# ScalarE in place of VectorE for the seventh level's score copy and for the normalisation, in a fused linear-attention and two-network kernel

## The chip, the cores and the metric

The kernel runs on one core of one Trainium2 chip. The metric is the device time of the whole kernel in microseconds (us), and the time of a kernel is the median of its runs. Engines are named as in the profile: PE is TensorE's matmul stream and PEld its weight loads, DVE is VectorE, ACT is ScalarE, POOL is GpSimd, SP is SyncE, which here only issues DMAs.

## The reference, cut to what matters

Four batches of eight heads go through a recurrence over 768 steps with a state of 48 x 48 per head; its output becomes rows of 384 numbers, which two networks then process.

```python
for t in range(S):                       # B, H, S, D = 4, 8, 768, 48
    cur = einsum('bhd,bhe->bhde', u * k[t], v[t])
    y[t] = einsum('bhd,bhde->bhe', r[t], state + cur)
    state = w[t][..., None] * state + einsum('bhd,bhe->bhde', k[t], v[t])
x = y as (3072, 384)
xn = x / sqrt(mean(x * x, -1) + 1e-6) * rms_g
x = (silu(xn @ w_gate) * (xn @ w_val)) @ w_out             # 384 -> 1536 -> 384
out = max(x @ w1, x @ w2, x @ w3) @ w_out2                 # 384 -> 768 -> 384
```

## The kernel before, in words

**Tiles, duos, levels.** The 768 steps are six tiles of 128 steps; in each, the four batches are handled as two duos of two batches (`j` = 0 and 1). For a duo, `duo_steps` runs seven levels. A level joins blocks of 1, 2, 4, ... 64 steps: POOL rescales the keys (`rescale`, L1172), DVE rescales the queries (`rescale_r`, L918; at the seventh level L913 into `rD`), PE computes the scores between the two halves of every block (`scores`, L502, into `ps_sc`), and DVE takes them from PSUM into the score matrix `A` (`take_scores`) and multiplies the decays (`double_blocks`, L931). At levels two to six taking is a masked copy (L944); at the seventh it is a plain copy of 64 partitions by 512 numbers (L952), 24 times in all. ACT copies the unscaled left half of the queries into `rD` there (`copy_r_left`, L714). The first tile has no earlier state, and so neither the L913 nor the L714 work.

**The tail of a duo.** PE transposes the keys (`k_token_major`, L539) once a batch's last scores have been taken and POOL's last rescale is done. ACT copies them back (`k_back`, L733). PE multiplies state and scores with values into `ps_desk` (`attended`, L521 and L526) and updates the state (L548). DVE adds the step's own term (L987, L958, L994), adds PSUM's result to `xn` (`add_y`, L1000), and updates the state (L1012, L1028; in the first tile a copy, L1026). ACT sums the squares of each row (`squares`, L722) and makes the mean (L725), POOL raises it to the power -1/2 (`inverse_rms`, L1186), and DVE multiplies `xn` by that (`normalise`, L1034, 128 x 384 numbers, 24 times). When all four batches are normalised, PE transposes `xn` (`x_transposed`, L563), ACT and DVE split it into two parts (`x_hi` L740, `x_lo` L1046), and the first network may begin on it.

**The order.** There is no scheduler: every engine runs its own list in program order. The first network on the tile before is cut in 36 parts, `part(n, p)`, put into the slots of `duo_steps` of the current tile: part 3f computes gate f on PE (sigmoid on ACT, L702), part 3f+1 value f (two products on DVE, L887 and L890), part 3f+2 the output of f-1 on PE, and of f the split into `h_hi` (ACT, L706) and `h_lo` (POOL, L1145). Networks of tile 0 are halved (256 columns): the first two batches are worked on beside tile 0's second duo, the other two beside tile 1, so the network has 256 columns there and 512 from tile 2 on. In tile 0 the network's weights are also split, in pieces, by ACT (`weight_piece`, L691) and DVE (L875, L877); the sixth piece stands in slot 13, after the seventh level. Tiles 2 to 4 are a loop. After the attention a last first-network pass and the six tiles of the second network follow.

**What waits for the two moved operations.** PE's L539 and L526 wait for the copies of the seventh level; PE's L563 waits for the normalisation, and POOL's next power for the normalisation before it.

Of the kernel before, what the change touches and what calls it, by code (L numbers as in the profile page):

```python
# [39 lines left out]
P = 128  # L40
# [5 lines left out]
def rwkv_moe_kernel(nc, rc, kc, wc, r, k, v, u, g_w1, v_w1, o_w1, rms_g, w1, w2, w3, o_w2, out):  # L46
# [9 lines left out]
    STEPS = DUOS * LEVELS * 2  # L56
    SCORES = DUOS * (LEVELS - 1) * 2
    PASSES = TILES + 1
    assert S == TILES * T and H == 2 * PAIRS and rc.shape[3] == PAD
# [4 lines left out]
    with ExitStack() as ctx:  # L64
# [111 lines left out]
        scores_done = sem("scores_done")  # L176
        scores_used = sem("scores_used")
        state_decayed = sem("state_decayed")
# [47 lines left out]
        def score(duo, level, j):  # L226
            return (duo * (LEVELS - 1) + level - 1) * 2 + j

        def first_tile(a):

            return isinstance(a, int) and a == 0
# [247 lines left out]
        def _(pe):  # L479
# [8 lines left out]
            def scores(a, duo, level, j):  # L488
                if level == 0:
                    return  # L490
                h = 1 << level
                after(pe, r_scaled, a, STEPS, r_nth(a, duo, level - 1, j))
                after(pe, k_scaled, a, STEPS, k_nth(a, duo, level - 1, j))
                if level == 1 and duo and last_tile(a):
                    after(pe, scores_used, a, SCORES, score(duo - 1, LEVELS - 1, j) + 1)
                elif level == 1:
                    after(pe, u_taken, a, B, 2 * duo + j - 1)
                else:
                    after(pe, scores_used, a, SCORES, score(duo, level, j) - 1)
                for q in range(PAIRS):  # L500
                    rights = rB[j][:, :, q, :].rearrange("p o (n two h) -> p o n two h", two=2, h=h)[:, :, :, 1, :]
                    last = mm(ps_sc[:, j, q * T:(q + 1) * T], kT[2 * duo + j][:, q, :], rights, start=True, stop=True)  # L502
                last.then_inc(scores_done, 1)

            def attended(a, duo, j):
# [7 lines left out]
                if not first_tile(a):  # L513
                    after(pe, r_scaled, a, STEPS, r_nth(a, duo, LEVELS - 1, j))
                    after(pe, r_odd_scaled, a - 1, B, b + 1)
                    after(pe, r_left_copied, a - 1, 2 * B, 2 * b + 2)
                after(pe, scores_used, a, SCORES, score(duo, LEVELS - 1, j) + 1)
                after(pe, v_in[j], a, 16 * DUOS, 16 * (duo + 1))
# [11 lines left out]
            def k_token_major(a, duo, j):  # L530
                if last_tile(a):
                    return
                after(pe, scores_used, a, SCORES, score(duo, LEVELS - 1, j) + 1)
                if isinstance(a, int) and a == duo == j == 0:
# [142 lines left out]
        def _(act):  # L677
# [30 lines left out]
            def copy_r_left(a, duo, j):  # L708
# [4 lines left out]
                for o, rows in enumerate(HEAD_ROWS):  # L713
                    nc.scalar.activation(rD[j][rows, :, 0:T // 2], rB[j][rows, o, :, 0:T // 2], ACT.Copy  # L714
                                         ).then_inc(r_left_copied, 1)

            def squares(a, duo, j):
                b = 2 * duo + j
# [32 lines left out]
            def duo_steps(a, duo, slot):  # L751
                for level in range(LEVELS):
                    for j in range(2):
                        if level == LEVELS - 1:
                            copy_r_left(a, duo, j)
                        slot(2 * level + j)
                k_back(a, duo, 0)
                k_back(a, duo, 1)
                slot(TAIL_AT)
                squares(a, duo, 0)  # L760
                slot(TAIL_AT + 1)
                squares(a, duo, 1)
                slot(TAIL_AT + 2)
                slot(TAIL_AT + 3)
# [100 lines left out]
        def _(dve):  # L865
# [67 lines left out]
            def take_scores(a, duo, level, j):  # L933


                if level == 0:
                    return
                h = 1 << level
                n = T // (2 * h)
                dst, src = A[:, j, :, :, :], ps_sc[:, j, :]  # L940
                if level < LEVELS - 1:
                    dst = dst.rearrange("p q o (n two h) -> p (q o) n two h", two=2, h=h)[:, :, :, 1, :]
                    every_head = mask[:, level, :].rearrange("p (o n h) -> p o n h", o=1, h=h)
                    nc.vector.copy_predicated(dst, every_head.broadcast_to([P, H, n, h]),  # L944
                                              src.rearrange("p (g n h) -> p g n h", g=H, h=h)
                                              ).then_inc(scores_used, 1)
                else:

                    rows = slice(0, h)
                    if first_tile(a):  # L950
                        after(dve, scores_done, a, SCORES, score(duo, level, j) + 1)
                    nc.vector.tensor_copy(dst[rows, :, :, h:T].rearrange("p q o h -> p (q o) h"),  # L952
                                          src[rows, :].rearrange("p (m h) -> p m h", h=h)
                                          ).then_inc(scores_used, 1)

# [74 lines left out]

            def normalise(a, duo, j):
                b = 2 * duo + j
                after(dve, rstd_done, a, B, b + 1)
                nc.vector.tensor_scalar(xn[:, b, :], xn[:, b, :], rstd[:, j:j + 1], None, ALU.mult  # L1034
                                        ).then_inc(xn_done, 1)

            def split_x2_lo(i):
# [11 lines left out]
            def duo_steps(a, duo, slot):  # L1049
# [15 lines left out]
                add_to_state(a, duo, 0)  # L1065
                normalise(a, duo, 0)
                own_term(a, duo, 1)
# [3 lines left out]
                slot(TAIL_AT + 2)  # L1071
                normalise(a, duo, 1)
                add_to_state(a, duo, 1)
# [208 lines left out]
```

## Time and profile before

| what | value |
|---|---|
| median of 3 runs | 1035.41 us (1034.87 to 1040.9) |
| profiled execution, span from first to last instruction | 1033.2 us |
| PE busy, share of the span | 994.7 us, 96% |
| DVE busy | 631.9 us, 61% |
| POOL busy | 389.0 us, 38% |
| ACT busy | 246.1 us, 24% |
| mean granted TensorE clock | 0.985 of full speed |

The page gives the profiled execution's span; the median of the runs is 2.2 us above it, and no separate time of that execution is shown. Times in the rows are microseconds from the span's start. A busy PE is not a PE at its peak, since matmuls are pipelined and their ends are modelled.

### The profile page before, as it was taken

The numbers are of one execution on the slowest core, as the hardware profiler recorded it, in microseconds if no ns is written. First come the engines' busy times: TensorE is split into PE (matmuls) and PEld (weight loads), VectorE is DVE, ScalarE is ACT, GpSimd is POOL, SyncE is SP. The second block draws the span as 40 slices with busy tenths as digits, with TensorE's granted clock in tenths as the row PEclk, the third lists the DMA queues.
The fourth block names the chain that finished last, engine by engine and source line by source line (L and its number), as shares of the span: only waits on it lengthen the run. The fifth ranks groups of instructions, "written<-read, shape, count | busy, mean of one in ns | idle before, by whom it ended". The sixth has DMA issues, their size and how long they took to land.

```text
span 1033.2 us, 16322 instructions
## 1 busy us (share of the span) xinstructions
PE 994.7 (96%) x5680; PEld 880.2 (85%) x5680; DVE 631.9 (61%) x1047; ACT 246.1 (24%) x488; POOL 389.0 (38%) x396
## 2 busy tenths in 40 slices
PE   5788989999999999999999999999999999999998
PEld 4677989888888888888888888888888888888988
DVE  7878699978786887778887878444331312121221
ACT  2233322222122121322122222333331212121211
POOL 5423465545563545444554545221020201011111
PEclk9689999999999999999999999999999999999999
DMA  6523212303021221204030310211301010101000
GB/s 202 172 89 107 78 61 64 112 13 124 32 78 46 90 62 44 78 1 141 12 100 23 111 44 4 93 46 53 116 1 62 1 61 13 48 15 46 23 8 31
DMA packets 36217, 64.61 MB, mean 63 GB/s; under 512 B 4928, under 2 KB 22720, under 8 KB 36160
## 3 DMA queue, kind: packets, MB, share of 16 engines
q1 hardware_dynamic: 30288, 52.12, 15.4%
q10 hardware_dynamic: 5872, 11.80, 3.6%
q8 instruction: 27, 0.44, 0.2%
q14 instruction: 30, 0.25, 0.1%
HBM read 54.46 MB, written 9.44 MB: 62 GB/s over the span
## 4 chain that ended last, share of the span: by engine, by line
PE 86%; DVE 8%; issue 4%; POOL 1%; ACT 1%; DMA 0%; SPq 0%; DVEq 0%; POOLq 0%
PE ps_sc L502 9%; PE ps_acc L484 8%; PE ps_acc L486 8%; PE ps_acc L485 8%; PE ps_gate L484 6%; PE ps_gate L486 6%; PE ps_val L484 6%; PE ps_val L486 6%; PE ps_gate L485 6%; PE ps_val L485 6%; PE ps_desk L526 4%; PE ps_sc L486 2%; PE ps_sc L484 2%; PE ps_sc L485 2%; DVE rB L918 2%
## 5 line engine op out<-in xcount | busy, mean ns | idle before, releaser
L1172 POOL TENSOR_TENSOR kT<-kT,wT 128x256 f32<-128x256 f32 x164 | 163.2, 995 | 169.2 <-PE ps_sc L502 121.3
L502 PEld LDWEIGHTS ps_sc<-rB,kT 128*128 128x128 f32 x1152 | 152.9, 198 | 30.2 <-DVE rB L918 18.3
L502 PE MATMUL ps_sc<-rB,kT 128*128 128x128 f32 x1152 | 159.3, 284 | 19.6 <-DVE rB L918 9.8
L918 DVE TENSOR_TENSOR rB<-rB,wT 128x512 f32<-128x512 f32 x144 | 122.5, 856 | 43.3 <-PE ps_sc L502 33.7
L1145 POOL TENSOR_TENSOR h_lo<-act_h,h_hi 128x512 fp32r<-128x512 f32 (+1 forms) x83 | 100.0, 1205 | 118.9 <-ACT h_hi L706 115.9
L1240 POOL TENSOR_TENSOR h_lo<-h2f,h_hi 128x512 fp32r<-128x512 f32 x36 | 46.3, 1286 | 247.5 <-ACT h_hi L856 247.5
L484 PE MATMUL ps_gate<-x_hi,wg_hi 128*128 128x512 f32 (+1 forms) x252 | 97.3, 386 | 8.4 <-DVE act_h L887 6.6
L944 DVE COPY_PREDICATED A<-mask,ps_sc 128x512 f32<-128x512 uint8 x120 | 99.8, 832 | 0.0
L706 ACT ACTIVATE h_hi<-act_h 128x512 fp32r<-128x512 f32 (+1 forms) x84 | 47.9, 571 | 213.9 <-DVE act_h L890 213.7
L484 PE MATMUL ps_acc<-h_hi,wo_hi 128*128 128x512 f32 (+1 forms) x252 | 95.7, 380 | 0.5 <-POOL h_lo L1145 0.3
L484 PE MATMUL ps_val<-x_hi,wv_hi 128*128 128x512 f32 (+1 forms) x252 | 96.2, 382 | 0.0
L702 ACT ACTIVATE act_h<-ps_gate 128x512 f32<-128x512 f32 (+1 forms) x84 | 45.0, 536 | 213.7 <-PE ps_gate L486 213.6
L486 PE MATMUL ps_gate<-x_hi,wg_lo 128*128 128x512 f32 (+1 forms) x252 | 92.1, 365 | 0.0
L486 PE MATMUL ps_val<-x_hi,wv_lo 128*128 128x512 f32 (+1 forms) x252 | 91.7, 364 | 0.0
L485 PE MATMUL ps_gate<-x_lo,wg_hi 128*128 128x512 f32 (+1 forms) x252 | 91.6, 363 | 0.0
L485 PE MATMUL ps_val<-x_lo,wv_hi 128*128 128x512 f32 (+1 forms) x252 | 91.2, 362 | 0.0
L486 PE MATMUL ps_acc<-h_hi,wo_lo 128*128 128x512 f32 (+1 forms) x252 | 90.9, 361 | 0.0
L485 PE MATMUL ps_acc<-h_lo,wo_hi 128*128 128x512 f32 (+1 forms) x252 | 90.5, 359 | 0.0
L1121 DVE TENSOR_TENSOR h2f<-h2f,ps_val 128x512 f32<-128x512 f32 x18 | 12.4, 688 | 106.2 <-PE ps_val L486 106.2
L887 DVE TENSOR_TENSOR act_h<-act_h,ps_gate 128x512 f32<-128x512 f32 (+1 forms) x84 | 50.6, 603 | 35.5 <-ACT act_h L702 35.3
L890 DVE TENSOR_TENSOR act_h<-act_h,ps_val 128x512 f32<-128x512 f32 (+1 forms) x84 | 51.3, 611 | 32.7 <-PE ps_val L486 30.3
L484 PE MATMUL ps_acc<-x_hi,w_hi 128*128 128x512 f32 x162 | 63.0, 389 | 0.0
(135 smaller groups left out, 1971.5 us busy)
## 6 DMA issues: line engine op xcount, KB each, us to landing
kT<-in_k_channels SPq DMA_DIRECT2D x24, 256.0 KB, 3.4
wT<-in_w_channels SPq DMA_DIRECT2D x24, 256.0 KB, 4.1
rB<-in_r_channels SPq DMA_DIRECT2D x48, 128.0 KB, 2.6
kL<-in_k_tokens SPq DMA_DIRECT2D x24, 192.0 KB, 2.4
rL<-in_r_tokens SPq DMA_DIRECT2D x24, 192.0 KB, 2.5
vL<-in_v_tokens SPq DMA_DIRECT2D x24, 192.0 KB, 2.4
x_scratch<-x1s SPq DMA_DIRECT2D x6, 768.0 KB, 4.3
xn<-x_scratch SPq DMA_DIRECT2D x6, 768.0 KB, 4.2
```

The source lines that it names most:

```text
L484: mm(dst, lhs[0], rhs[0], start=start, stop=False)
L485: mm(dst, lhs[0], rhs[1], start=False, stop=False)
L486: return mm(dst, lhs[1], rhs[0], start=False, stop=stop)
L502: last = mm(ps_sc[:, j, q * T:(q + 1) * T], kT[2 * duo + j][:, q, :], rights, start=True, stop=True)
L706: nc.scalar.activation(h_hi[:, f % 2, toks], act_h[:, f % 2, toks], ACT.Copy).then_inc(h_hi_done, 1)
L887: tt(hidden, hidden, ps_gate[:, toks], ALU.mult).then_inc(gate_used, 1)
L890: tt(hidden, hidden, ps_val[:, toks], ALU.mult).then_inc(val_used, 1)
L918: tt(rights, rights, decay, ALU.mult).then_inc(r_scaled, 1)
L944: nc.vector.copy_predicated(dst, every_head.broadcast_to([P, H, n, h]), src.rearrange("p (g n h) -> p g n h", g=H, h=h)).then_inc(scores_u ...
L1145: tt(h_lo[:, f % 2, toks], act_h[:, f % 2, toks], h_hi[:, f % 2, toks].bitcast(F32), ALU.subtract).then_inc(h_lo_done, 1)
L1172: tt(half(kT[b][:, :, :], h, 0), half(kT[b][:, :, :], h, 0), block_decay(b, h, 1), ALU.mult).then_inc(k_scaled, 1)
L1240: tt(h2_lo[:, f, :], h2f[:, f % 2, :], h2_hi[:, f, :].bitcast(F32), ALU.subtract).then_inc(h2_lo_done, 1)
```

## The change

The seventh level's score copy leaves DVE's `take_scores` and becomes ACT's `take_top_scores`, ahead of `copy_r_left` in the same slot. `normalise` leaves DVE and becomes an ACT activation with the scale `rstd` per partition, behind `squares` of the same batch; ACT waits there for POOL's power. The semaphore `scores_used` is split into `masked_taken` (DVE) and `top_taken` (ACT), and PE's waits follow. Cut to its core:

```diff
-    after(pe, scores_used, a, SCORES, score(duo, LEVELS - 1, j) + 1)     # attended
+    after(pe, top_taken, a, B, b + 1)
...
-    after(pe, scores_used, a, SCORES, score(duo, LEVELS - 1, j) + 1)     # k_token_major
+    after(pe, top_taken, a, B, 2 * duo + j + 1)
...
+            def take_top_scores(a, duo, j):
+                h = T // 2
+                after(act, scores_done, a, SCORES, score(duo, LEVELS - 1, j) + 1)
+                if isinstance(a, int) and a == duo == j == 0:
+                    act.wait_ge(a_zeroed, 2)
+                nc.scalar.activation(A[0:h, j, :, :, h:T].rearrange("p q o h -> p (q o) h"),
+                                     ps_sc[0:h, j, :].rearrange("p (m h) -> p m h", h=h), ACT.Copy
+                                     ).then_inc(top_taken, 1)
+
+            def normalise(a, duo, j):
+                b = 2 * duo + j
+                after(act, rstd_done, a, B, b + 1)
+                nc.scalar.activation(xn[:, b, :], xn[:, b, :], ACT.Copy, scale=rstd[:, j:j + 1]
+                                     ).then_inc(xn_done, 1)
...
                         if level == LEVELS - 1:
+                            take_top_scores(a, duo, j)
                             copy_r_left(a, duo, j)
...
                 squares(a, duo, 0)
+                normalise(a, duo, 0)
                 slot(TAIL_AT + 1)
                 squares(a, duo, 1)
+                normalise(a, duo, 1)
...
-                    nc.vector.tensor_copy(dst[rows, :, :, h:T].rearrange("p q o h -> p (q o) h"),
-                                          src[rows, :].rearrange("p (m h) -> p m h", h=h)
-                                          ).then_inc(scores_used, 1)
...
-            def normalise(a, duo, j):
-                b = 2 * duo + j
-                after(dve, rstd_done, a, B, b + 1)
-                nc.vector.tensor_scalar(xn[:, b, :], xn[:, b, :], rstd[:, j:j + 1], None, ALU.mult
-                                        ).then_inc(xn_done, 1)
...
-                normalise(a, duo, 0)          # DVE's duo_steps, after add_to_state(0)
...
-                normalise(a, duo, 1)          # DVE's duo_steps, after slot TAIL_AT + 2
```

ACT's list in the first duo of the first tile, before the change, from the DMA that loads the seventh weight piece to that piece's own split (`wv_hi` is the sixth piece, `wo_hi` the seventh):

```order
L683 DMA x1s<-in_moe_w_out 128x2x384
L691 ACTIVATE wv_hi<-xn,gcol 128x768
L683 DMA x1s<-in_moe_w_out 128x2x384
L733 ACTIVATE kT<-ps_sc 128x512 x2
L691 ACTIVATE wo_hi<-x1s 128x768
```

And the same place with the change (line numbers are those of the changed file):

```order
L688 DMA x1s<-in_moe_w_out 128x2x384
L727 ACTIVATE A<-ps_sc 64x8x64 x2
L696 ACTIVATE wv_hi<-xn,gcol 128x768
L688 DMA x1s<-in_moe_w_out 128x2x384
L753 ACTIVATE kT<-ps_sc 128x512 x2
```

The two score copies now stand ahead of the sixth weight piece (`wv_hi`), which had nothing of the attention in front of it.

DVE's list in tile 1, at the seventh level of a duo, before the change (`rD` is the scaled right half of the queries, `wT` the decays, `act_h` the network's hidden part):

```order
L913 TENSOR_TENSOR rD<-rB,wT 64x4x64
L952 COPY A<-ps_sc 64x8x64
L913 TENSOR_TENSOR rD<-rB,wT 64x4x64
L952 COPY A<-ps_sc 64x8x64
L931 TENSOR_TENSOR wT<-wT 128x4
L887 TENSOR_TENSOR act_h<-act_h,ps_gate 128x256
```

And with the change:

```order
L936 TENSOR_TENSOR rD<-rB,wT 64x4x64 x2
L954 TENSOR_TENSOR wT<-wT 128x4
L910 TENSOR_TENSOR act_h<-act_h,ps_gate 128x256
L913 TENSOR_TENSOR act_h<-act_h,ps_val 128x256
L954 TENSOR_TENSOR wT<-wT 128x4
```

The two copies are gone from between the rescales of the queries and the products of the network.

ACT's list over the same duo of tile 1 with the change, from the last `h_hi` of the levels to the second batch's normalisation:

```order
L711 ACTIVATE h_hi<-act_h 128x256
L727 ACTIVATE A<-ps_sc 64x8x64
L719 ACTIVATE rD<-rB 64x4x64 x2
L707 ACTIVATE act_h<-ps_gate 128x256
L727 ACTIVATE A<-ps_sc 64x8x64
L719 ACTIVATE rD<-rB 64x4x64 x2
L753 ACTIVATE kT<-ps_sc 128x512 x2
L711 ACTIVATE h_hi<-act_h 128x256
L742 ACTIVATE junk,ss<-xn 128x384
L745 ACTIVATE ms<-ss 128x1
L734 ACTIVATE xn<-xn,rstd 128x384
L707 ACTIVATE act_h<-ps_gate 128x256
```

Before the change this list had the same rows without the two `A` copies and without `xn<-xn,rstd`; what stood behind them stays in its order.

## Rows read from the trace of the kernel before

**Rows 1.** By stretch: length, busy PE, PEld, DVE, ACT, POOL (counts), PEclk, DMA share, GB/s.

```profile
125.00:166.00 41.00, 38.37 (x327) 37.65 (x326) 37.94 (x76) 10.00 (x27) 22.57 (x27) 1.00 0.22 71
...
216.00:730.00 514.00, 514.00 (x2927) 446.07 (x2926) 383.20 (x628) 123.89 (x243) 240.60 (x229) 1.00 0.19 61
```

**Rows 2.** Who PE waited for: us in total, times, longest us.

```profile
PE ps_gate L484 <- DVE act_h L887: 6.6, 7, 1.3
PE ps_sc L539 <- DVE A L952: 5.5, 5, 2.1
PE ps_gate L563 <- DVE xn L1034: 1.5, 1, 1.5
```

**Rows 3.** Timeline, first duo of tile 1: start, us, engine, line [idle before].

```profile
150.04 0.86 ACT L714 ACTIVATE rD<-rB 64x256 f32<-64x256 f32 x2 [0.56 <-PE ps_sc L502]
151.45 0.82 POOL L1172 TENSOR_TENSOR kT<-kT,wT 128x256 f32<-128x256 f32 x1
151.71 0.83 DVE L913 TENSOR_TENSOR rD<-rB,wT 64x256 f32<-64x256 f32 x1
152.47 0.67 DVE L952 COPY A<-ps_sc 64x512 f32<-64x512 f32 x1
153.20 0.66 PE L539 MATMUL ps_sc<-ident,kT 128*128 128x128 f32 x4 [2.12 <-DVE A L952]
154.13 0.66 PE L539 MATMUL ps_sc<-ident,kT 128*128 128x128 f32 x4 [0.28 <-DVE A L952]
165.25 0.42 DVE L890 TENSOR_TENSOR act_h<-act_h,ps_val 128x256 f32<-128x256 f32 x1 [1.10 <-PE ps_val L486]
```

**Rows 4.** Costliest groups, shapes apart: busy us, mean ns of one, idle before.

```profile
L952 DVE COPY A<-ps_sc 64x512 f32<-64x512 f32 x24 | 16.1, 674 | 0.4 <-PE ps_sc L502 0.4
L1034 DVE TENSOR_SCALAR xn<-xn,rstd 128x384 f32<-128x384 f32 x24 | 11.0, 460 | 6.6 <-POOL rstd L1186 6.2
L749 ACT ACTIVATE x1s<-ps_acc 128x512 f32<-128x512 f32 x15 | 7.9, 599 | 7.3 <-PE ps_acc L486 7.3
L691 ACT ACTIVATE wo_hi<-x1s 128x768 fp32r<-128x768 f32 x5 | 4.2, 834 | 0.0
L691 ACT ACTIVATE wg_hi<-x1s,gcol 128x768 fp32r<-128x768 f32 x4 | 3.7, 929 | 3.0 <-DMA x1s<-in_moe_w_gate 3.0
```

**Rows 5.** Timeline, first duo of tile 0, from its last weight pieces to the normalisation.

```profile
30.49 0.94 ACT L691 ACTIVATE wv_hi<-xn,gcol 128x768 fp32r<-128x768 f32 x1 [3.12 <-DVE wv_lo L877]
...
38.29 1.37 POOL L1172 TENSOR_TENSOR kT<-kT,wT 128x256 f32<-128x256 f32 x1 [0.84 <-PE ps_sc L502]
38.87 2.03 PE L539 MATMUL ps_sc<-ident,kT 128*128 128x128 f32 x8 [0.75 <-DVE A L952]
39.33 1.14 DVE L877 SCALAR_TENSOR_TENSOR wv_lo<-xn,gcol,wv_hi 128x768 fp32r<-128x768 f32 x1
...
41.37 0.55 DVE L987 TENSOR_REDUCE diag<-prod 128x8 f32<-128x384 f32 x1 [0.90 <-POOL prod L1159]
...
51.51 0.98 DVE L1034 TENSOR_SCALAR xn<-xn,rstd 128x384 f32<-128x384 f32 x1 [1.55 <-POOL rstd L1186]
```

**Rows 6.** Timeline, end of tile 0, from the last power to PE's last wait.

```profile
119.80 0.40 ACT L706 ACTIVATE h_hi<-act_h 128x256 fp32r<-128x256 f32 x1
119.97 0.55 POOL L1186 TENSOR_TENSOR rstd<-ms,minus_half 128x1 f32<-128x1 f32 x1 [5.37 <-ACT ms L725]
120.49 0.74 POOL L1145 TENSOR_TENSOR h_lo<-act_h,h_hi 128x256 fp32r<-128x256 f32 x1
121.98 0.28 PE L484 MATMUL ps_acc<-h_hi,wo_hi 128*128 128x256 f32 x1
124.30 0.39 PE L484 MATMUL ps_acc<-h_hi,wo_hi 128*128 128x256 f32 x1 [0.32 <-POOL h_lo L1145]
```

**Rows 7.** Timeline of ACT at the end of tile 2's first duo.

```profile
264.57 0.63 ACT L706 ACTIVATE h_hi<-act_h 128x512 fp32r<-128x512 f32 x1 [2.43 <-DVE act_h L890]
```

**Rows 8.** Busy time by stretch, after a wait of tile 0's second duo (columns as above).

```profile
101.40:105.90 4.50, 4.50 (x25) 4.50 (x26) 3.41 (x8) 0.82 (x3) 2.64 (x3) 0.62 0.12 28
```

More of the change, by code:

```diff
@@ L57, in rwkv_moe_kernel @@
     SCORES = DUOS * (LEVELS - 1) * 2
+    MASKED_SCORES = DUOS * (LEVELS - 2) * 2
     PASSES = TILES + 1
@@ L176, in rwkv_moe_kernel @@
         scores_done = sem("scores_done")
-        scores_used = sem("scores_used")
+        masked_taken = sem("masked_taken")
+        top_taken = sem("top_taken")
         state_decayed = sem("state_decayed")
@@ L227, in score, with masked @@
             return (duo * (LEVELS - 1) + level - 1) * 2 + j
+        def masked(duo, level, j):
+            return (duo * (LEVELS - 2) + level - 1) * 2 + j
         def first_tile(a):
@@ L494, in scores @@
                 if level == 1 and duo and last_tile(a):
-                    after(pe, scores_used, a, SCORES, score(duo - 1, LEVELS - 1, j) + 1)
+                    after(pe, top_taken, a, B, 2 * (duo - 1) + j + 1)
                 elif level == 1:
@@ L498, in scores @@
                 else:
-                    after(pe, scores_used, a, SCORES, score(duo, level, j) - 1)
+                    after(pe, masked_taken, a, MASKED_SCORES, masked(duo, level - 1, j) + 1)
                 for q in range(PAIRS):
@@ L933, in take_scores @@
             def take_scores(a, duo, level, j):
-                if level == 0:
+                if level in (0, LEVELS - 1):
                     return
@@ L939, in take_scores @@
                 n = T // (2 * h)
[L940 to L945, printed above, removed]
-                                              ).then_inc(scores_used, 1)
[L947 to L951, printed above, removed]
-                    nc.vector.tensor_copy(dst[rows, :, :, h:T].rearrange("p q o h -> p (q o) h"),
-                                          src[rows, :].rearrange("p (m h) -> p m h", h=h)
-                                          ).then_inc(scores_used, 1)
+                dst = A[:, j, :, :, :].rearrange("p q o (n two h) -> p (q o) n two h", two=2, h=h)[:, :, :, 1, :]
+                every_head = mask[:, level, :].rearrange("p (o n h) -> p o n h", o=1, h=h)
+                nc.vector.copy_predicated(dst, every_head.broadcast_to([P, H, n, h]),
+                                          ps_sc[:, j, :].rearrange("p (g n h) -> p g n h", g=H, h=h)
+                                          ).then_inc(masked_taken, 1)
             def times_sums(out, values, sums):
```

## The prediction

> **What bounds the kernel now.** I read the busy times by stretch first, then PE's waits, then the timeline where a wait stands. From 216 to 730 us PE is busy in 514.00 of 514.00 us at the full granted clock (1.00, the level of 2.4 GHz), and DVE in 383.20 of them [rows 1]. There the time is PE's own, and an instruction taken from DVE gives nothing. Before that it is otherwise: in the 41 us of tile 1's first duo PE is busy 38.37 us and DVE 37.94 us [rows 1]; both are nearly full, and PE stops where DVE is late. Of PE's waits over the whole span three bear on the change [rows 2]: 5.5 us for the seventh level's copy (L952), 1.5 us for the normalisation (L1034), both of which the change takes off DVE, and 6.6 us in seven waits for a network product on DVE (L887), which it leaves. The longest wait for L952 is 2.12 us, followed by 0.28 us, in tile 1 [rows 3]; the second duo of tile 1 shows the same two. One of 0.75 us is in tile 0 [rows 5]. So the gain is to be looked for in the first 216 us, and what is gained there shifts the rest as a whole.
>
> **What one instruction costs.** DVE loses 24 copies at 674 ns (16.1 us) and 24 normalisations at 460 ns (11.0 us) [rows 4], 27.1 us of busy time, nearly all of it beside a PE that doesn't wait. ScalarE's copy of 512 numbers from PSUM takes 599 ns; I use 0.60 us for the score copy, whose 64 partitions are 512 numbers long. For the normalisation no row has the shape. Between 512 numbers (599 ns) and 768 (834 ns) a number costs 0.92 ns, so 384 would take 0.48 us; with a scale per partition the 768 take 929 ns, 95 ns more [rows 4]; together 0.58 us. Its bounds are 0.48 us (scale free) and 0.93 us (the 768 row).
>
> The Trainium skill ("ScalarE: Activation LUTs", Rules for kernel authors) advises against this change: copies and products by a constant belong on VectorE, which can be faster per element. The rows agree for the normalisation (0.46 against an estimated 0.58 us) and not for the copy (0.67 against 0.60 us); over 24 of each that is 1 us of engine time, and it enters the sum only where ScalarE itself is waited for.
>
> **Tile 1, the main term.** In the first duo PE's transposes start at 153.20 and 154.13 us, each behind an L952 on DVE, which itself stands behind L913 at 151.71 us [rows 3]. With the change the copy waits for the scores alone. The second batch's scores are done just before 150.04 us, when ACT leaves its wait for them [rows 3]; ACT's copy then ends about 150.65 us. What is late next is POOL: its last rescale of the second batch runs from 151.45 for 0.82 us, to 152.27 us [rows 3]. So the second transposes can begin about 152.35 instead of 154.13 us: PE gains 1.78 us. PE then needs L913, done at 152.54 us, while its transposes run until about 153.0 us: hidden. DVE is two copies ahead (two intervals of about 0.6 us), so it can follow; at the end of the duo it waited 1.10 us for PE's value matmuls anyway (L890 at 165.25 us [rows 3]), so DVE moves there with PE, and the normalisation behind that wait (some 0.3 us to the next start) goes too. I take 1.8 us per duo, 3.6 us for the two duos of tile 1. Bounds: 2.4 us per duo, all of 2.12 + 0.28 us; and 1.2 us if POOL's rescale takes the 1.37 us that another of its kind took [rows 5].
>
> **Tile 0, first duo.** PE's wait of 0.75 us before L539 at 38.87 us [rows 5] goes for the first batch. The second batch's transposes need POOL's rescale, 38.29 + 1.37 = 39.66 us [rows 5], about where they ran. If POOL keeps that time the gain is near 0; if DVE's copies beside it had stretched it towards 0.82 us [rows 3], it is 0.55 us. I take 0.4 us, since DVE will stand idle there. A cost lies beside it. ACT's sixth weight piece ran at 30.49 us and now stands behind both copies, so it runs at about 38.8 to 39.75 us; DVE's half of it started at 39.33 us and now starts at about 39.8 us, ending by 40.95 us. The own term behind it waited 0.90 us for POOL, until 41.37 us [rows 5]; that cover takes the delay, with 0.4 us to spare. Without the cover it would cost up to 0.5 us. At the end of the duo DVE's normalisation took 0.98 us on the way to PE's transposes [rows 5]; ScalarE's 0.58 us makes that 0.4 us shorter. Tile 0's first duo: 0.8 us, between 0.0 (cover gone and POOL unchanged) and 1.3 us.
>
> The Trainium skill ("SBUF — State Buffer", Who interferes with whom) says that a copy or scalar multiply on VectorE can hold the port pair that it shares with GpSimd for a whole instruction, and the other then waits. The row of the 0.98 us normalisation, twice the 460 ns mean [rows 4, 5], is what such a wait would look like, with no proof here; by that rule POOL's rescales beside the old copies would be shorter too, and the sum 0.5 us larger.
>
> **Tile 0, second duo.** Nothing moves until its seventh level, and PE doesn't wait for the copies there. At its end ScalarE's in-order list costs something: POOL's power runs from 119.97 to 120.52 us, so the normalisation on ACT ends about 121.2 us, and `h_hi`, which ran at 119.80 us, comes behind it; with its 0.40 us and POOL's 0.74 us for `h_lo` the split is ready about 122.4 us, and PE wanted it at 121.98 us [rows 6]: 0.4 us. Later PE waited 0.32 us anyway, for the next `h_lo`, at 124.30 us [rows 6], and that absorbs most. Cost 0.1 us, between -0.3 us (if DVE, free of its normalisation, makes the products earlier) and 0.5 us.
>
> **Tiles 2 to 5.** ACT has the room. Its tightest place is `h_hi` behind the second normalisation, where it sat idle for 2.43 us [rows 7]; the added wait for POOL's 0.55 us power [rows 6], some 0.2 us of handing over and the 0.58 us make 1.35 us. Cost 0, gain 0. If the cover were gone, `h_lo` would be late by the excess, in each of the 10 duos with such a slot at most.
>
> **Sum.** 3.6 + 0.8 - 0.1 = 4.3 us off the span of 1033.2 us, so 1028.9 us; with the 2.2 us that lie between this span and the median of the runs, 1031.1 us.
>
> **Rivals.**
> A: the removed wait is replaced by POOL. Tile 1's second rescale is the next to arrive, by only 1.8 us, and POOL's times vary (0.82 and 1.37 us [rows 3, 5]). Then 2 x 1.2 us remain in tile 1, nothing in tile 0's first duo and -0.4 us at its end: 2.0 us, 1033.4 us. If ScalarE's copies came no earlier than DVE's, the change would do nothing: 1035.4 us. Against that stands ACT's own row at 150.04 us, 2.4 us ahead of the first L952 [rows 3].
> B: more than I count. All of PE's waits for L952 in tile 1 go (4.8 us), tile 0 gives 1.3 us, and the stretch from 101.40 to 105.90 us, in which the granted clock is 0.62 of full speed [rows 8], doesn't come back: 4.5 x 0.38 = 1.7 us. 7.8 us: 1027.6 us. Ahead of that stretch stands the last of the seven waits for L887, which the change doesn't remove, so the last part is unlikely.
> C, slower: the clock. In tile 0's second duo PE stops seven times for L887, and only after the last does the clock fall, to a mean of 0.62 over 4.5 us between the levels of 1.2 and 2.4 GHz [rows 2, 8]. The waits stay, but their place in time moves by the 0.8 us of tile 0. If the clock fell after more of them, each fall would cost 1.7 us by that row; the third uses up the gain of 4.3 us (5.1 us), and with four the time is 1031.1 + 6.8 = 1037.9 us. With six it is 1041.3 us. For it: the clock does fall here without any change; against: six of the seven waits had no such fall.
>
> **How the numbers follow.** The forecast has a chance of 0.62, A 0.2, B 0.09, C 0.09. The range takes A whole, nearly all of B and the near half of C: 1028.0 to 1036.5 us. A measurement of this kernel tells about 1% from no change, 10.4 us: faster by more than that would be below 1025.1 us, beyond B, 0.03; slower would be above 1045.8 us, beyond six falls, 0.02; within 1%: 0.95.
>
> **What would show it.** PE's wait for the seventh level's copy gone from its list, L539 of tile 1 following POOL's rescale; tile 1's two duos shorter by some 1.8 us each; DVE's busy time lower by about 27 us and ACT's higher by about 28 us; PE busy in all of the stretch of 514 us, only earlier. I am wrong if tile 1's duos stay as long as they were, if PE begins to wait for ACT after 216 us, or if the span moves by more than PE's waits before 216 us allow.

## The result and the profile after

The changed kernel's median is 1029.43 us (9 runs, 1028.76 to 1031.72), beside 1035.44 us for the kernel before in the same comparison (9 runs, 1034.38 to 1041.67). The ratio is 0.9923, with a 95% interval of 0.9904 to 0.9942: 0.8% faster. The medians lie 6.0 us apart and the two profiled spans 5.4 us (1033.2 and 1027.8 us); the ratio says more, about 8 us, since it weighs all runs and those before reach up to 1041.7 us. The forecast of 1031.1 us is 1.7 us too high; its 4.3 us of gain were too few, and, as the runs below show, were also put in the wrong places.

The page of the profile after, its line of busy times (share of the span, instructions):

```profile
PE 987.8 (96%) x5680; PEld 873.3 (85%) x5680; DVE 609.9 (59%) x999; ACT 273.3 (27%) x536; POOL 390.7 (38%) x396
```

DVE is 22.0 us less busy and ACT 27.2 us more. The two moved groups, shapes apart (busy us, mean ns of one, idle before), answer to [rows 4]:

```profile
L734 ACT ACTIVATE xn<-xn,rstd 128x384 f32<-128x384 f32 x24 | 14.8, 616 | 15.9 <-POOL rstd L1190 15.9
L727 ACT ACTIVATE A<-ps_sc 64x512 f32<-64x512 f32 x24 | 14.2, 592 | 30.8 <-PE ps_sc L507 30.6
```

DVE gave up 27.1 us of instructions and got only 22.0 us back, so others of its instructions became longer; tile 1 shows which. Who PE waits for now (us in total, times, longest us), the rows that answer to [rows 2]:

```profile
PE ps_gate L489 <- DVE act_h L910: 7.1, 7, 1.8
PE ps_desk L531 <- DVE xn L1012: 2.1, 1, 2.1
PE ps_sc L544 <- POOL kT L1176: 1.8, 2, 0.9
PE ps_gate L568 <- ACT xn L734: 1.4, 1, 1.4
PE ps_desk L526 <- DVE xn L1012: 1.2, 2, 0.6
```

The wait for the seventh level's copy (5.5 us before) is gone. In its place stand POOL's last rescale, 0.9 us per duo of tile 1, and `add_y` (L1012) on DVE, 0.6 us per duo there and 2.1 us in tile 0. The seven waits for the network's product stayed (7.1 us, 6.6 before).

The first duo of tile 1 after (start, us, engine, line, idle before), with the wait that ends tile 1's part in the last row; it answers to [rows 3]:

```profile
147.34 0.60 PE L544 MATMUL ps_sc<-ident,kT 128*128 128x128 f32 x4
147.89 0.82 POOL L1176 TENSOR_TENSOR kT<-kT,wT 128x256 f32<-128x256 f32 x1
148.15 1.60 DVE L936 TENSOR_TENSOR rD<-rB,wT 64x256 f32<-64x256 f32 x2
148.85 0.63 PE L544 MATMUL ps_sc<-ident,kT 128*128 128x128 f32 x4 [0.91 <-POOL kT L1176]
149.54 1.06 POOL L1163 TENSOR_TENSOR prod<-prod,ub 128x384 f32<-128x384 f32 x1
149.67 0.95 DVE L954 TENSOR_TENSOR wT<-wT 128x4 f32<-128x4 f32 x1
150.55 0.40 DVE L910 TENSOR_TENSOR act_h<-act_h,ps_gate 128x256 f32<-128x256 f32 x1
154.10 0.55 DVE L1012 TENSOR_TENSOR xn<-xn,ps_desk 128x384 f32<-128x384 f32 x1
154.71 1.13 PE L526 MATMUL ps_desk<-state,rD 128*128 128x96 f32 x8 [0.61 <-DVE xn L1012]
...
206.06 0.49 PE L489 MATMUL ps_gate<-x_hi,wg_hi 128*128 128x512 f32 x1 [0.86 <-DVE x_lo L1052]
```

And rows of the same timeline before that are not among [rows 3]:

```profile
153.07 0.40 DVE L913 TENSOR_TENSOR rD<-rB,wT 64x256 f32<-64x256 f32 x1
154.00 0.35 DVE L931 TENSOR_TENSOR wT<-wT 128x4 f32<-128x4 f32 x1
154.28 0.40 DVE L887 TENSOR_TENSOR act_h<-act_h,ps_gate 128x256 f32<-128x256 f32 x1
157.83 0.55 DVE L1000 TENSOR_TENSOR xn<-xn,ps_desk 128x384 f32<-128x384 f32 x1
159.24 1.06 PE L521 MATMUL ps_desk<-state,rD 128*128 128x96 f32 x8
...
211.46 0.49 PE L484 MATMUL ps_gate<-x_hi,wg_hi 128*128 128x512 f32 x1 [0.86 <-DVE x_lo L1046]
```

Count from the moment PE comes to the key transposes: 153.20 - 2.12 = 151.08 us before [rows 3], 147.34 us after. The second batch's transposes begin 3.05 us later before and 1.51 us later after: 1.54 us gained, close to the forecast 1.8. But PE's attention of the second batch begins 8.16 us later before and 7.37 us after: only 0.79 us is left. The reason is DVE. Its first network product starts 3.20 us behind PE's arrival before and 3.21 us after, and `add_y` ends at 7.30 and 7.31 us: **two copies fewer, and DVE is no earlier.** The two rescales of the queries took 0.83 + 0.40 us [rows 3 and above] and take 1.60 us, and the small product of decays took 0.35 and takes 0.95 us.

The Trainium skill ("SBUF — State Buffer", Who interferes with whom) says that an instruction on VectorE with two inputs in SBUF contends with a GpSimd instruction that reads SBUF, and that one with at most one SBUF input, outside its two-port modes, does not. The rows are in line with it: the removed copies read PSUM alone, and what now stands in their place reads SBUF twice while POOL runs its own rescales and products; the 0.95 us of L954 end at 150.62 us, with POOL's product that began at 149.54 us and took 1.06. No run here takes POOL's work away, so the cause of the longer instructions is argued, not shown.

From PE's arrival at tile 1's first key transposes to the wait on `x_lo` it is 211.46 - 151.08 = 60.38 us before and 206.06 - 147.34 = 58.72 us after: tile 1 gave 1.7 us, 0.8 per duo. From there to the end both take 821.7 us (1033.2 - 211.46; 1027.8 - 206.06): what comes behind tile 1 gave nothing, as forecast. The other 3.7 us of these two profiles lie in tile 0. Its timeline after, answering to [rows 5] and [rows 6]:

```profile
38.81 0.62 POOL L1176 TENSOR_TENSOR kT<-kT,wT 128x256 f32<-128x256 f32 x1 [0.85 <-PE ps_sc L507]
...
40.13 1.20 DVE L900 SCALAR_TENSOR_TENSOR wv_lo<-xn,gcol,wv_hi 128x768 fp32r<-128x768 f32 x1 [1.40 <-ACT wv_hi L696]
40.33 1.88 PE L531 MATMUL ps_desk<-vL,A 128*128 128x48 f32 x16
...
45.26 2.09 PE L531 MATMUL ps_desk<-vL,A 128*128 128x48 f32 x16 [2.12 <-DVE xn L1012]
...
46.76 0.61 ACT L734 ACTIVATE xn<-xn,rstd 128x384 f32<-128x384 f32 x1 [0.67 <-POOL rstd L1190]
...
116.93 0.62 ACT L734 ACTIVATE xn<-xn,rstd 128x384 f32<-128x384 f32 x1 [0.67 <-POOL rstd L1190]
...
118.72 0.39 PE L489 MATMUL ps_acc<-h_hi,wo_hi 128*128 128x256 f32 x1 [0.21 <-POOL h_lo L1149]
```

And PE's two rows of that duo before, which are not among [rows 5]:

```profile
40.68 3.49 PE L526 MATMUL ps_desk<-vL,A 128*128 128x48 f32 x16
...
45.75 3.54 PE L526 MATMUL ps_desk<-vL,A 128*128 128x48 f32 x16
```

POOL's rescale of the first duo fell from 1.37 to 0.62 us and the normalisation from 0.98 to 0.61 us. The first is not shown to be the copies' doing: the kernel before itself, in two later profiles, took 0.62 and 0.70 us for that rescale, and in tile 0's second duo, at 106.39 us, it took 0.62 us beside a copy. The sixth weight piece, behind the copies on ACT, made DVE wait 1.40 us. The new stall at the tile's end is 0.21 us. And the clock: the stretch that had a granted clock of 0.62 [rows 8] is at full clock in this run (length, busy PE, PEld, DVE, ACT, POOL with counts, PEclk, DMA share, GB/s):

```profile
98.00:106.00 8.00, 6.77 (x59) 6.73 (x58) 4.57 (x12) 3.35 (x8) 5.58 (x7) 1.00 0.34 116
...
150.00:165.00 15.00, 14.39 (x124) 14.13 (x123) 13.11 (x25) 4.47 (x13) 7.84 (x9) 1.00 0.36 109
...
196.00:202.00 6.00, 6.00 (x54) 6.00 (x54) 4.47 (x11) 2.67 (x9) 1.10 (x2) 1.00 0.41 124
```

Two questions were left: how much of the gain is the clock's, and why the kernel before spreads over 7 us when the changed one does not.

### The profile page after: what moved, and what is told of

Read it like the earlier page. It is cut to its first block, busy times and chain, and to the rows that moved or that the text cites. A ratio compares the mean times of both kernels' runs of the same rounds, so it can differ in the third digit from the quotient of the medians.

```text
span 1027.8 us, 16311 instructions
## 1 busy us (share of the span) xinstructions
PE 987.8 (96%) x5680; PEld 873.3 (85%) x5680; DVE 609.9 (59%) x999; ACT 273.3 (27%) x536; POOL 390.7 (38%) x396
## 4 chain that ended last, share of the span: by engine, by line
PE 86%; DVE 8%; issue 3%; ACT 1%; POOL 1%; DMA 1%; SPq 0%; DVEq 0%; POOLq 0%; ACTq 0%
PE ps_sc L507 10%; PE ps_acc L489 8%; PE ps_acc L491 8%; PE ps_acc L490 8%; PE ps_gate L489 6%; PE ps_val L489 6%; PE ps_val L491 6%; PE ps_gate L491 6%; PE ps_val L490 6%; PE ps_gate L490 6%; PE ps_desk L531 3%; PE ps_sc L491 2%; PE ps_sc L489 2%; PE ps_sc L490 2%; DVE A L964 2%
## 5 line engine op out<-in xcount | busy, mean ns | idle before, releaser
L941 DVE TENSOR_TENSOR rB<-rB,wT 128x512 f32<-128x512 f32 x144 | 119.3, 834 | 39.4 <-PE ps_sc L507 35.0
L954 DVE TENSOR_TENSOR wT<-wT 128x128 f32<-128x128 f32 (+6 forms) x160 | 60.8, 406 | 4.3 <-POOL kT L1176 4.3
```

Of the source, the lines that this page charges most:

```text
L941: tt(rights, rights, decay, ALU.mult).then_inc(r_scaled, 1)
L954: tt(left, left, half(w[:, :, :], h, 1)[:, :, 0:1], ALU.mult).then_inc(tot_done, 1)
```

## The experiments

Each kernel is compared with the kernel before on the same chip. The median of the kernel before was 1035.4 to 1039.7 us in these comparisons, so kernels from different ones are to be compared by their ratios. The theory at the start was the prediction's (waits of PE in tile 1), the first rival its B (the clock).

**The moves apart.** In all of these the semaphores are those of the changed kernel, and a move is undone by giving the instruction back to DVE at its old place:

```diff
                         if level == LEVELS - 1:
-                            take_top_scores(a, duo, j)
+                            if copy_on_act(a):
+                                take_top_scores(a, duo, j)
...
                 squares(a, duo, 0)
-                normalise(a, duo, 0)
+                if norm_on_act(a):
+                    normalise(a, duo, 0)
```

Copies alone (`copy_on_act` true everywhere, `norm_on_act` nowhere):

> ScalarE takes the seventh level's copies, VectorE keeps the normalisation. The blind sum: 3.6 us of tile 1 nearly whole and 0.4 us of tile 0, so about 3.5 us off. Theory M (the operations, sized anew from the trace after: 0.9 us per duo of tile 1, where PE now waits for POOL's last rescale and for add_y; the rest in tile 0): about 1.6 us from tile 1 with the old end of tile 0 near nothing, 1.5 to 3 us off in all. Theory K (tile 0's gain is PE's clock, which rises earlier in the first duo once PE doesn't stop at the copies): the transposes of xn come about 1.5 us earlier with a granted clock near 1 around 40 to 47 us, and 3.5 to 5 us off in all.

Normalisation alone:

> ScalarE takes the normalisation, VectorE keeps the copies. The blind sum: 0.4 us of tile 0's first duo, some 0.3 us per duo of tile 1, less 0.1 us: 0.9 us off. M: 0.4 to 1 us off. K: the same, and the clock of the first duo as in the kernel before (0.5 from 36 to 60 us), since PE still stops for the copies; if it rises at about 40 us all the same, the copies are not what moved the clock.

Both, in tile 0 only:

> Both moves in tile 0, tiles 1 to 5 as before. The blind sum: 0.7 us off. K: 3.5 us off, as the trace after shows it by the end of tile 0, with no slow stretch behind the seventh wait near 100 us, and the two duos of tile 1 41.9 us long. Rival (tile 0's shift is the luck of a single run): no more than 1 us off and runs spread as those of the kernel before.

Both, in the later tiles only:

> Both moves in tiles 1 to 5, tile 0 as before. The blind sum: 3.6 us off. M and K alike: 1.9 us off, the two duos of tile 1 about 41.1 us long, PE waiting there 0.9 us for POOL's rescale and 0.6 us for add_y; tile 0 as in the kernel before, with the slow stretch near 101 us. Then runs at 1040 us should appear among its runs as among those of the kernel before, some 2 us lower.

| kernel | median us | lowest to highest | ratio to before, 95% |
|---|---|---|---|
| copies alone (6 runs) | 1031.8 | 1030.65 to 1032.35 | 0.9944 (0.9925 to 0.9963) |
| normalisation alone (12) | 1038.04 | 1033.88 to 1042.89 | 1.0018 (0.9999 to 1.0036) |
| tile 0 only (12) | 1034.69 | 1030.75 to 1037.49 | 0.997 (0.9952 to 0.9989) |
| later tiles only (6) | 1031.61 | 1030.32 to 1033.83 | 0.9944 (0.9923 to 0.9964) |
| before, beside them (23) | 1037.09 | 1035.04 to 1041.39 | |

The normalisation alone gains nothing. The copies carry the gain, and most of it in the later tiles. None of the four came as expected: copies alone came 5.3 us below the kernel before where 5 was the most expected, the normalisation alone 1 us above it where 0.4 to 1 us of gain was expected, and the later tiles only 5.5 us below it where 3.6 was the most, without the runs at 1040 us that were expected there. Tile 0 only came 2.4 us below it, between the sums of 0.7 and 3.5.

The two kernels with one move alone have a cost besides that neither the kernel before nor the changed one has. In their profiles the time from tile 1's `x_lo` wait to the end is 823.3 us instead of 821.7, and PE waits 1.39 us for a masked copy in tile 5; for copies alone:

```profile
557.59 1.13 PE L515 MATMUL ps_sc<-rB,kT 128*128 128x128 f32 x8 [1.39 <-DVE A L985]
```

The profile of normalisation alone has the same wait, of 1.39 us, at 559.1 us, and none of the other profiles has it. Why it comes with one move and goes with both is open.

The table has a second message in its third column: wherever the copies of tile 1 stay on DVE, single times reach 1037 to 1043 us; where they move to ACT, none is above 1034 us. The trace of the tile-0-only kernel says why: its tile 1 takes 61.48 us from the first key transposes to the `x_lo` wait, where the kernel before took 211.46 - 153.20 = 58.26 us with the same instructions, and its granted clock is 0.66 between 190 and 200 us:

```profile
190.00:200.00 10.00, 8.23 (x43) 7.99 (x44) 7.02 (x15) 2.43 (x6) 5.99 (x7) 0.66 0.32 92
```

New theory (a fall is a stretch at the lower of the clock's two levels): **TensorE's stop of 2.1 us before the key transposes is in some executions followed by a fall of the clock, and what the copies gain is mostly that these falls no longer come.**

**Other profiles of the kernel before, unchanged.** One (1041.08 us), then two more (1035.89 and 1036.21 us):

> The kernel before, unchanged, for another profile. Theory: a time at the upper end of its spread (1038 to 1041) goes with a granted clock below 1.00 in the tail of a duo of tile 1, behind the 2.1 us stop at the key transposes; a time near 1035 shows 1.00 there. Rival: an upper time shows full clock in tile 1 and its delay elsewhere.

> The kernel before, unchanged, another profile. Theory: a time of 1034.5-1036 goes with a granted clock of about 0.6 in some 4 us between 100 and 106 us and with 1.00 in tile 1; one of 1032-1033 with neither; one above 1038 with falls in the tails of tile 1's duos. Rival: times and these stretches don't go together.

> As for the third profile of the kernel before: the time follows from which of the two places shows a granted clock below 1.00.

The windows of the run of 1041.08 us (columns as above), tile 1's two tails being 150:165 and 196:207:

```profile
150.00:165.00 15.00, 13.80 (x79) 13.57 (x80) 9.38 (x21) 2.43 (x6) 5.39 (x6) 0.66 0.26 84
165.00:190.00 25.00, 24.50 (x209) 24.23 (x209) 23.39 (x46) 4.30 (x12) 13.57 (x16) 1.00 0.09 24
...
196.00:202.00 6.00, 4.18 (x25) 3.94 (x25) 5.76 (x12) 1.62 (x3) 5.49 (x6) 0.78 0.26 76
202.00:207.00 5.00, 5.00 (x28) 5.00 (x28) 1.31 (x4) 0.82 (x3) 0.55 (x1) 0.58 0.34 104
```

and its timeline at the first of them, with the end of tile 1:

```profile
150.92 0.66 PE L539 MATMUL ps_sc<-ident,kT 128*128 128x128 f32 x4 [2.13 <-DVE A L952]
...
154.42 3.54 PE L526 MATMUL ps_desk<-vL,A 128*128 128x48 f32 x16
...
217.07 0.49 PE L484 MATMUL ps_gate<-x_hi,wg_hi 128*128 128x512 f32 x1 [0.85 <-DVE x_lo L1046]
```

The stop is as long as in [rows 3] (2.13 and 2.12 us). Behind it the 16 products of the attention take 3.54 us, where they take 1.91 us at full clock: the level of 1.2 in place of 2.4 GHz. Tile 1 takes 217.07 - 150.92 = 66.15 us, 7.9 us more than in [rows 3]'s run: two falls, 4.7 us in the first duo and 3.2 us in the second. The other two runs show one, both in the second duo; of 1035.89 us:

```profile
150.00:165.00 15.00, 13.99 (x120) 13.76 (x121) 12.71 (x30) 4.06 (x12) 7.11 (x9) 1.00 0.29 89
...
196.00:202.00 6.00, 6.00 (x32) 6.00 (x32) 2.35 (x5) 0.82 (x3) 1.41 (x2) 0.54 0.45 124
```

Their tile 1 takes 61.48 and 61.44 us: a fall there costs 3.2 us. So of the three expectations the first was right (the upper time has falls in tile 1); the middle times did not go with the stretch at 101 to 106 us, as expected, but with one fall in tile 1. The run profiled before the prediction had a fall in tile 0 [rows 8] and none in tile 1.

**The stop filled, nothing moved.** The kernel before, with 14 transposes of the identity ahead of the key transposes in both duos of tile 1; their results are not used:

```diff
+                if isinstance(a, int) and a == 1:
+                    after(pe, y_taken, a, B, 2 * duo)
+                    for _ in range(14):
+                        nc.tensor.transpose(ps_desk[:, 0:P], ident[:, :], ident[:, :])
                 k_token_major(a, duo, 0)
                 k_token_major(a, duo, 1)
```

> The kernel before (both operations on VectorE) with 14 transposes of the identity into ps_desk, results unused, ahead of the key transposes in both duos of tile 1, so that TensorE works through most of its 2.1 us stop there. Theory (clock): part of what the copies gain in tile 1 is that this stop sometimes lets the granted clock fall for the tail of the duo, as in the profile of the tile-0-only kernel (0.66 in 190 to 200 us); with TensorE kept busy the falls go though the wait itself stays, so the single times lose their upper part (nothing above 1037) and the median falls from about 1037.1 to 1034.5-1035.5. Rival (the wait alone counts, the spread has another cause): same median as before, 1036-1038, and single times up to 1041 as before.

1033.2 us (6 runs, 1032.18 to 1034.97), ratio 0.9945 (0.9924 to 0.9966), beside 1039.7 us for the kernel before (17 runs, up to 1041.62). Timeline of the second duo, and then the windows of both tails:

```profile
190.55 1.69 PE L546 MATMUL ps_desk<-ident 128*128 128x128 f32 x14
192.84 0.66 PE L557 MATMUL ps_sc<-ident,kT 128*128 128x128 f32 x4 [0.60 <-DVE A L985]
```

```profile
150.00:165.00 15.00, 14.11 (x122) 13.64 (x121) 12.70 (x29) 3.94 (x11) 7.07 (x9) 1.00 0.29 89
...
196.00:202.00 6.00, 6.00 (x55) 6.00 (x55) 5.08 (x11) 0.82 (x3) 1.56 (x3) 1.00 0.55 168
```

The key transposes still wait for DVE's copy, and tile 1 takes the same 58.26 us as in the best case of the kernel before. Yet the upper times are gone and 0.55% is won, as much as the copies alone won. The upper times went as the theory said, and the median fell further than its 1034.5 to 1035.5 us; the rival (1036 to 1038 us, times up to 1041) is out.

**The stop put back, everything else as changed.** PE's key transposes of tile 1 also wait for DVE's last rescale of the queries:

```diff
+                if isinstance(a, int) and a == 1:
+                    after(pe, r_scaled, a, STEPS, r_nth(a, duo, LEVELS - 1, 1))
                 k_token_major(a, duo, 0)
```

> The changed kernel with one wait more: in tile 1 TensorE's key transposes also wait for VectorE's last rescale of the queries, which it needs a little later anyway, so that TensorE stops once for about 2.4 us there, as it did for 2.1 us in the kernel before. VectorE, ScalarE and GpSimd do the same as in the changed kernel. Theory (the stop itself lets the clock fall): the single times spread again, from about 1030 to above 1036, the median rises by 3 us or more, and a profile of an upper time shows the granted clock below 1.00 in the tail of a duo of tile 1. Rival (the falls need VectorE's load, not the stop): only the lost time itself, about 1 us per duo, 1030.5-1032, with a narrow spread.

1030.64 us (12 runs, 1028.82 to 1037.35), ratio 0.9955 (0.9929 to 0.9981). Timeline and windows of its profile:

```profile
150.59 1.65 PE L544 MATMUL ps_sc<-ident,kT 128*128 128x128 f32 x8 [2.29 <-DVE rD L938]
```

```profile
150.00:165.00 15.00, 14.41 (x112) 14.42 (x113) 10.92 (x24) 5.17 (x13) 5.64 (x8) 0.89 0.29 89
...
196.00:202.00 6.00, 6.00 (x56) 6.00 (x54) 5.14 (x10) 1.43 (x4) 2.14 (x3) 1.00 0.53 149
```

The spread is back (4 of 12 above 1033 us, none of the changed kernel's 15 runs), and so is a fall, a short one behind the first stop. The median rose by 1.2 to 1.7 us (over 1029.43 and 1028.98, of other comparisons), not by the 3 expected; by itself it would fit the rival (1030.5 to 1032 us), and only the spread and the fall speak against that. The one fall in the profile is short; how often falls came in the 12 runs is not known. So the stop alone, without the copies on DVE, is enough for a fall. Taken over all 18 profiles of tile 1 in this study: of 16 stops of 2.1 to 2.3 us seven were followed by a fall, of 20 of 0.92 us or less none. A shorter stop was followed by one elsewhere: in tile 0's second duo all 18 profiles have a stop of 1.23 or 1.24 us near 100 us (for L887, or its line in the other kernels), and three of them show a fall behind it as in [rows 8], one of these with both moves made. The change leaves that stop in place.

**Tile 0.** Unused transposes of the identity in tile 0's first duo, 6 after level 4 and 12 after level 5, in the kernel before and in the changed one; then in the changed one 20 more ahead of the second batch's attention and 12 ahead of the transposes of `xn`; then all of these, and those of tile 1, in the kernel before:

> The kernel before with 6 transposes of the identity after level 4 and 12 after level 5 in tile 0's first duo, results unused, so that TensorE doesn't stand still there. Theory (clock): the granted clock of 0.50 from 36 to 56 us comes from TensorE's stops in the first duo; with them filled the attention and the transposes at 52.5 us run at the higher level, the transposes come 1.5-2 us earlier, and the time falls by 1.5-3 us against before. Rival (VectorE is what the first duo waits for, whatever the clock): within 0.7 us of before.

> The changed kernel with the same 6 and 12 unused transposes in tile 0's first duo. Theory (clock): if the change already gained tile 0's 3.5 us by an earlier return of the full clock, little is left: 0 to -1.5 us against the changed kernel's 1029.4. Rival (the change's gain in tile 0 was VectorE's and GpSimd's time and the clock is still the limit): a further 2 to 3 us off, 1026.5-1027.5.

> The changed kernel with 6 and 12 unused transposes after levels 4 and 5 of tile 0's first duo, 20 more ahead of the second batch's attention (where TensorE stops for 3.1 us) and 12 ahead of the transposes of xn. Theory (clock): the stretch from 43 to 56 us, at 0.50 so far, is worked through at the higher level; the 16 products of the attention take 1.9 instead of 3.65 us, and the first gate and value products 0.28 instead of 0.41 us each: 2 to 4 us off, 1025.5-1027.5. Rival (VectorE and the weights set the pace there): within 0.7 us of 1028.9.

> The kernel before with all those unused transposes in tile 0's first duo and with the 14 in each duo of tile 1. Theory (most of what the change gave in the median is the clock's, and can be had with VectorE doing the work): 1028-1031, single times within 3 us of each other. Rival (the moved instructions themselves are worth the 6 us): 1033-1036.

> The kernel before with the unused transposes in tile 0 and tile 1, unchanged, another profile. Theory: its median of 1034.1 lies 2.3 us over its first profile's 1031.75 because of a fall of the clock near 100 to 106 us, as in the kernel before; then a run of 1033.5-1034.5 shows it. Rival: the clock is full from 66 to 216 us and the time lies in later waits of TensorE for VectorE or for the weights in tile 0's first duo.

| kernel | median us | lowest to highest | ratio to before, 95% |
|---|---|---|---|
| before, 6 and 12 (12 runs) | 1036.83 | 1031.76 to 1041.93 | 0.9978 (0.9956 to 1.0) |
| changed, 6 and 12 (6) | 1028.91 | 1028.1 to 1029.57 | 0.9901 (0.9881 to 0.9921) |
| changed, 6, 12, 20, 12 (6) | 1027.86 | 1026.38 to 1030.71 | 0.9902 (0.9871 to 0.9933) |
| before, all and tile 1 (12) | 1034.07 | 1031.75 to 1035.32 | 0.997 (0.995 to 0.9989) |

Filling tile 0 of the kernel before leaves its spread; whether it gains is not settled (0 to 4.6 us by the interval). In the changed kernel the first filling brings 0.5 us by the medians (the theory: 0 to 1.5). The second brings 1.1 us against the changed kernel on the same chip (1028.98 us, below), between the theory's 2 to 4 and the rival's 0.7. Both ratios have intervals that overlap the changed kernel's. So the clock of tile 0's first duo has about 1 us left to give there, if any. The kernel before with everything filled missed its theory (1028 to 1031 us) by 3 us and landed in its rival's range (1033 to 1036 us: the moved instructions themselves are worth the gain). Its second profile has full clock from 66 to 216 us, so the expected fall near 100 us was not the reason either; it shows another:

```profile
45.92 3.50 PE L547 MATMUL ps_gate<-ident 128*128 128x128 f32 x20
49.26 1.88 PE L539 MATMUL ps_desk<-vL,A 128*128 128x48 f32 x16
```

When the clock was already low, PE had no stop there to fill, and the 20 transposes themselves delayed the attention by 3.3 us. Work that is added to keep an engine awake is paid for wherever there is no stop. So this kernel doesn't separate the clock's share from the instructions'; the filling of tile 1 alone does it better.

**Which move works in tile 0.** The changed kernel with tile 0's copies alone back on DVE, and the changed kernel again beside it:

> The changed kernel with the seventh-level copies of tile 0 alone back on VectorE. With the kernel that has the copies everywhere and the normalisation on VectorE (1031.8) and the changed kernel (1029.4) it shows which of the two moves makes tile 0's gain. Theory (it is the copies: PE's stop of 0.75 us before the first key transposes goes, and VectorE comes earlier to the own term): 1031-1032. Rival (it is the normalisation, which on ScalarE takes 0.61 us where VectorE's took 0.98 us): 1029-1030.

> The changed kernel, unchanged, beside the three others. Theory (the stop of 2.1 us in tile 1 was what let the clock fall, and it is gone): all single times between 1028.5 and 1032, full clock from 66 to 216 us. Rival (the falls come at other places too): single times above 1033.

1031.15 us (11 runs, 1029.99 to 1033.28; ratio 0.9937, 0.9916 to 0.9957) and 1028.98 us (6 runs, 1027.37 to 1030.67; 0.9911, 0.9881 to 0.9942). Tile 0's copies are worth 2.2 us by the medians when the normalisation is on ACT too, as the theory said (1031 to 1032 us), though the intervals overlap. The changed kernel again has full clock from 66 to 216 us, as expected, and times partly below the 1028.5 to 1032 us expected. The copies everywhere with the normalisation on DVE (1031.8) are no better than no move in tile 0 (1031.61), but the wait in tile 5 may hide a gain: up to tile 1's `x_lo` wait the profile of copies alone takes 207.31 us, and the two profiles of the changed kernel 206.06 and 207.18 us. So nothing in these profiles asks for the normalisation in tile 0's gain; how much the copies gain there is open between 0.6 us (that same point at 207.80 us without them) and the 2.2 us of the medians.

## Why the prediction was right and wrong

**Prices, right.** The copy was put at 0.60 us and takes 0.592, the normalisation at 0.58 (0.48 to 0.93) and takes 0.616. From 216 us on nothing changed. The Trainium skill ("ScalarE: Activation LUTs", Rules for kernel authors) sends products to VectorE, by the time per element; its row does not name copies. Here the opposite made the kernel 0.8% faster, since VectorE was the engine that was waited for and, as the filled stop shows, since the clock can fall behind that wait.

**Tile 0, near its sum of 0.7 us, by luck.** Where the three further profiles of the kernel before have no fall in tile 0, PE comes to tile 1's key transposes at 148.79, 148.60 and 148.97 us (their start less the stop); with tile 0 as changed it comes at 147.34 and 148.44 us (the changed kernel), 147.40 us (tile 0 only) and 148.30 us (stop put back). The means differ by 0.9 us, single profiles by 0.2 to 1.6 us. The run before the prediction came at 151.08 us: 1.5 us of what it took more are its fall at 101 to 106 us, since from the wait at 101.40 us on it took 49.7 us and the three others 48.1. The terms did not come as they were added. POOL's rescale became shorter, but the same happens in the kernel before; the prediction's sentence that the skill's rule would make it shorter beside the old copies does not hold, since these read PSUM and a copy beside it left it at 0.62 us. The stall at the end was 0.21 us for 0.4. "That cover takes the delay, with 0.4 us to spare" failed: DVE waited 1.40 us for the weight piece, and PE stopped 2.1 us for `add_y` behind it. PE's second attention still began 0.5 us earlier (45.26 for 45.75 us), because its first ran at full clock, 16 products in 1.88 us for 3.49. For the clock of the first duo the sum had no term.

**Tile 1, the main term, half its size.** 1.7 us in place of 3.6. The step that failed is "DVE is two copies ahead (two intervals of about 0.6 us), so it can follow". The transposes came 1.54 us earlier, nearly as said; DVE did not come earlier at all, and PE gave back 0.75 us up to the second batch's attention, 0.61 of it in a new wait for `add_y`. The lower bound of 1.2 per duo was too high too, since it was made of POOL's times alone.

**The clock, the wrong stretch and the wrong weight.** The direct terms come to 0.9 + 1.7 = 2.6 us, less than the forecast 4.3. The rest, 3.4 us in the medians and more in the ratio, is put down to falls that no longer come. That falls are removed is shown, by the filled stop (0.55% with nothing moved) and by the stop put back; their share is an estimate. The lowest times of one comparison, 1032.06 us for the kernel before and 1027.37 us for the changed one, lie 4.7 us apart, and would leave the falls only 1.3 us of the medians' 6.0. The failed step is in rival B, which priced only the fall at 101 to 106 us and called its leaving unlikely, and in rival C, which tied falls to the stops for L887 alone. The 2.12 us stops in tile 1 were counted as waiting time only, because the one profile showed no fall behind either (the first duo is in [rows 1]); three others showed four falls there, at 3.2 us and more each. That profile was one run of a kernel whose three times were 1034.87, 1035.41 and 1040.9 us; the third, 5.5 us higher, was the hint that was not read.

Rival A (POOL takes the wait's place) came about in part: POOL is waited for 0.9 us per duo, and its 2.0 us of gain are near the 2.6 us of the direct terms.

## What to carry to other kernels

A stop of TensorE costs its length and, in some runs, what the clock loses behind it: here 2.1 us of stop cost 3.2 or 4.7 us more where a fall came behind it. When single times of a kernel spread by several us, profile an upper one before pricing a change, and test a stop by filling it, which separates the wait from the clock. And an engine that is freed of instructions is not earlier by their sum if its remaining ones meet a neighbour's: look at where its next awaited result comes, not at its busy time.

## What had not been expected of the hardware

The same stop in the same program, 2.12 or 2.13 us in every profile of the kernel before, was followed by full clock in four of eight cases and by half clock in the other four, for 3.2 us of lost time (one fall) or 7.9 us (two). And DVE's rescales went from 0.83 + 0.40 to 1.60 us, and a product of 128 x 4 numbers from 0.35 to 0.95 us, once the two copies from PSUM between them were gone.
